# Matmuls on the high rows ahead of those on the low rows in the up products of two expert layers

### What is the reference?

```python
# first layer, two experts for each row
h = np.maximum(x[mask] @ w1[e], 0.0)
out[mask] += top2_w[mask, k, None] * (h @ w2[e])
# second layer, one expert for each row, with a capacity
h = np.maximum(np.einsum('ecd,edf->ecf', disp, w1), 0.0)
y = np.einsum('ecf,efd->ecd', h, w2)
out[i] = gate_w[i] * y[expert_idx[i], pos[i]]
```

### Which lines change?

Up products get a function of their own. It takes, for all four blocks, the two matmuls that read the high rows, then waits for the low rows, then takes the four matmuls that read them. The wait ahead of a tile's up product asks for the high part alone. The down products stay as they are.

```diff
+                def up_product(t, out_ap, weights_at):
+
+                    for b in range(DB):
+                        tile = slice(b * P, (b + 1) * P)
+                        pe.matmul(out_ap, split_x[:, 0, tile], arena[:, bass.ds(weights_at + b * F, 512)],
+                                  start=(b == 0), stop=False)
+                        pe.matmul(out_ap, split_x[:, 0, tile], arena[:, bass.ds(weights_at + DB * F + b * F, 512)],
+                                  start=False, stop=False)
+                    pe.wait_ge(z.x_split, 2 * t + 2)
+                    for b in range(DB):
+                        mm = pe.matmul(out_ap, split_x[:, 1, b * P:(b + 1) * P], arena[:, bass.ds(weights_at + b * F, 512)],
+                                       start=False, stop=(b == DB - 1))
+                    return mm
+
                 def up(t, e):
-                    pe.wait_ge(z.x_split, 2 * t + 2)
+                    pe.wait_ge(z.x_split, 2 * t + 1)
                     pe.wait_ge(w_low, PIECES * (E * s + e) + PIECES // 2)
                     for half in range(2):
-                        product(bank(2 + half, 512), split_x, DB, (e % 2) * BLOCK + half * 512, F).then_inc(z.h_done, 1)
+                        up_product(t, bank(2 + half, 512), (e % 2) * BLOCK + half * 512).then_inc(z.h_done, 1)
```

### Where does the old version spend its time?

The page is one execution under the profiler, slowest core; times in us unless marked ns, Lnnn a source line. Parts: engine busy times, 40 slices in busy tenths (PEclk is TensorE's granted clock), DMA queues, the critical chain, the costliest instruction groups (busy, mean ns, idle before and its releaser), DMA issues.

```text
span 930.3 us, 16761 instructions
## 1 busy us (share of the span) xinstructions
PE 841.4 (90%) x4655; PEld 706.8 (76%) x4656; DVE 535.6 (58%) x978; ACT 374.3 (40%) x630; POOL 568.4 (61%) x383
## 2 busy tenths in 40 slices
PE   4899999999994599999999999999945799999994
PEld 4688888888883488888888888888733578888883
DVE  5888888888885545554454444554417344445551
ACT  2877878778783321321111201111444023443110
POOL 7576675766712788965434434445880887998474
PEclk9999999999997699999999999999967799999998
DMA  7643535344696666854434334345681766676422
GB/s 162 169 116 89 135 104 129 94 136 131 267 413 225 189 231 233 259 182 169 135 119 152 130 130 135 136 135 167 194 271 69 164 211 193 227 242 205 127 99 104
DMA packets 78354, 157.63 MB, mean 169 GB/s; under 512 B 27892, under 2 KB 28660, under 8 KB 75638
## 3 DMA queue, kind: packets, MB, share of 16 engines
q1 hardware_dynamic: 44886, 68.13, 23.9%
q10 hardware_dynamic: 26624, 67.12, 22.4%
q0 software_dynamic: 6816, 22.04, 7.3%
HBM read 107.92 MB, written 49.33 MB: 169 GB/s over the span
## 4 chain that ended last, share of the span: by engine, by line
PE 76%; POOL 9%; issue 5%; DVE 4%; ACT 2%; DMA 2%; ACTq 0%; SPq 0%; POOLq 0%; DVEq 0%
PE banks L1484 15%; PE banks L1486 15%; PE banks L1485 15%; PE banks L1316 5%; POOL arena L807 4%; PE banks L1334 4%; PE banks L1335 4%; PE banks L1499 3%; PE banks L1307 3%; PE banks L1308 3%; PE banks L1284 3%; PE banks L1346 2%; PE banks L1473 2%; POOL tokens_and_shared L332 2%; ACT arena L915 1%
## 5 line engine op out<-in xcount | busy, mean ns | idle before, releaser
L807 POOL TENSOR_TENSOR arena<-raw_ring,arena 128x1024 fp32r<-128x1024 f32 x128 | 303.1, 2399 | 184.1 <-ACT arena L1002 183.4
L1002 ACT ACTIVATE arena<-raw_ring 128x1024 fp32r<-128x1024 f32 x128 | 133.6, 1058 | 408.0 <-PE banks L1486 207.0
L1484 PE MATMUL banks<-arena,split_x 128*128 x352 | 142.8, 406 | 5.3 <-DVE split_x L516 4.4
L1484 PE MATMUL banks<-arena,split_h 128*128 x352 | 141.2, 401 | 3.6 <-DVE split_h L549 3.3
L1486 PE MATMUL banks<-arena,split_x 128*128 x352 | 139.9, 397 | 0.0
L1485 PE MATMUL banks<-arena,split_x 128*128 x352 | 139.5, 396 | 0.0
L1486 PE MATMUL banks<-arena,split_h 128*128 x352 | 137.3, 390 | 0.0
L1485 PE MATMUL banks<-arena,split_h 128*128 x352 | 136.9, 389 | 0.0
L522 DVE TENSOR_SCALAR tokens_and_shared<-banks 128x512 f32<-128x512 f32 x88 | 60.5, 689 | 106.4 <-PE banks L1486 106.4
L1156 DVE TENSOR_TENSOR arena<-banks,arena 128x384 fp32r<-128x384 f32 x192 | 99.0, 542 | 20.3 <-ACT arena L930 20.3
L1150 DVE TENSOR_REDUCE top<-banks 128x1 f32<-128x768 f32 x96 | 91.0, 948 | 20.3 <-PE banks L1308 19.5
(11 more groups left out here) (206 smaller groups left out, 1397.2 us busy)
## 6 DMA issues: line engine op xcount, KB each, us to landing
raw_ring<-in_moe_w ACTq DMA_DIRECT2D x128, 512.0 KB, 4.0
tokens_and_shared<-rows_by_slot SPq DMA_DIRECT2D x38, 256.0 KB, 3.5
rows_by_slot<-arena SPq DMA_DIRECT2D x8, 1024.0 KB
raw_ring<-in_q SPq DMA_DIRECT2D x40, 192.0 KB, 3.6
raw_ring<-in_k SPq DMA_DIRECT2D x40, 192.0 KB, 4.0
results_by_slot<-tokens_and_shared SPq DMA_DIRECT2D x29, 256.0 KB, 3.5
rows_by_slot<-arena SPq DMA_DIRECT2D x5, 1028.0 KB
results_by_slot<-arena SPq DMA_DIRECT2D x5, 1024.0 KB
```

The costliest lines, as they stand in the source:

```text
L807: gp.tensor_tensor(arena[:, lo:lo + PIECE], ring[:, slot * PIECE:(slot + 1) * PIECE], arena[:, hi:hi + PIECE].bitcast(F32), ALU.subtract). ...
L1002: act.activation(arena[:, hi:hi + PIECE], ring[:, slot * PIECE:(slot + 1) * PIECE], ACT.Copy).then_inc(w_high, 1)
L1484: pe.matmul(out_ap, left[:, 0, tile], hi, start=(b == 0), stop=False)
```

### How fast was the old version?

| | us |
|---|---|
| median of 3 runs | 932.22 (930.06 to 934.56) |
| the profiled execution, its own time | 932.25 |
| its span | 930.3 |
| TensorE busy | 841.4 (90%) |
| TensorE weight loads busy (beside the matmuls) | 706.8 (76%) |
| GpSimd busy | 568.4 (61%) |
| VectorE busy | 535.6 (58%) |
| ScalarE busy | 374.3 (40%) |

### Did it help?

The edit hardly moved the run time (+0.28%).

The changed kernel took 934.23 us (median of 21 runs, 930.86 to 938.88) against 932.22 us for the kernel before (median of 21 runs, 928.74 to 934.56). The ratio is 1.0028, with a 95% interval of 1.0016 to 1.0041: slower by 1.5 to 3.8 us, where 2.4 us less had been forecast.

A forecast was written before the change was run, and what follows sets the result against it. TensorE was taken to set the time where the change acts, 90% busy over the span. 932.2 us less 2.9 for four earlier starts plus about 0.5 for addresses and waits gave 929.8 us, between 926.5 and 933.5.

The forecast's parts named there:

- likeliest case: Whole kernel: time stays within 0.5% of the kernel before, chance 0.85; faster by over 0.5% 0.09, slower by over 0.5% 0.06.
- the sign: Whole kernel: the change was forecast to be faster, 929.8 us against 932.2 us before.
- The first term: First and second tile of each expert stage: first matmul starts one VectorE step earlier, four times 0.73 us, 2.9 us off.
- The step that failed: Whole kernel: the earlier starts count where TensorE stands still for split rows, so all 2.9 us come off 932.2.
- The cost put against it: Low matmuls of each tile: address computed again, two 46 ns operations each, plus a wait per half; about 0.5 us in all.
- The strongest way to slower: Up products: address operations and middle wait drain TensorE's queue, 0.09 us for each of 88 halves, 7.9 us; 937.2 us total.

### Why was the prediction wrong?

It gave 929.8 us (926.5 to 933.5) and the kernel took 934.23 us. That the time stays within 0.5% was its likeliest case and held, but the sign was wrong and the range too low by 0.7 us.

**The main cause.** The gain at the start of each layer is handed to a wait that TensorE doesn't set. In both layers, one tile a little further on (the seventh of the first layer, the fourth of the second) is the first to be loaded from the scattered rows in `rows_by_slot`, and that load is issued when GpSimd's scatters have landed. TensorE reaches that tile sooner now and stands for its rows: 1.93 and 4.25 us in the trace of the change, against none and 0.89 us in that of the kernel before. With GpSimd's scatters issued sooner this wait is gone from the traces, the kernel before takes 927.67 us instead of 930.36 on the same chip, and the change takes 926.30 us. So the same edit that costs 1.5 to 3.8 us with the late rows saves 1.6 us without them (0.4 to 2.8; 2.2 us, 1.1 to 3.2, against the new order with the late start).

**The first term, four starts of 0.73 us, 2.9 us in all: right as a local saving.** The second tile of a layer starts 1.21 and 1.36 us sooner after the layer's first transposes, 2.6 us together. The idle times before the four starts fell from 1.75, 0.90, 1.76 and 0.91 us to 1.06, 0.28, 1.04 and 0.25 us.

**The step that failed: that a saving where TensorE stands still is a saving at the end.** The forecast took the four savings off the whole time and looked only at the waits on the line that it changed, at none behind them. The trace of before had the warning. Among the waits of TensorE (total, times, longest) was one of 0.89 us for rows from `rows_by_slot`, in the fourth tile of the second layer:

```profile
PE banks L1473 <- DMA tokens_and_shared<-rows_by_slot: 0.9, 1, 0.9
```

Its timeline at the two tiles that are first loaded from there:

```profile
379.70 0.60 PE L1473 MATMUL banks<-ident,tokens_and_shared 128*128 128x128 f32 x4
...
757.03 0.66 PE L1473 MATMUL banks<-ident,tokens_and_shared 128*128 128x128 f32 x4 [0.89 <-DMA tokens_and_shared<-rows_by_slot]
```

The load for the tile at 379.70 was issued at 375.98 us, 3.7 us earlier, and the median of such loads is 3.5 us from issue to landing, so it had next to no slack. What is saved ahead of a wait on something else only makes that wait longer, once the slack before it is used up.

**Why it is a loss and not merely nothing: in part open.** After a stall the matmuls may run at the lower clock. Stalls of 0.94 us and less kept the granted clock at 1.00. Of six stalls between 1.58 and 1.93 us four were followed by a lower one; all four of 2.5 us and more were, in the 4 us window of the stall or the one behind it. Of four tiles with stalls of 1.72 to 1.93 us, three with a fall to 0.57 or 0.67 took 3.94 to 4.26 us over the period of 12.27, the one at 1.00 2.62 us; less the stalls, the fall costs 1.2 to 1.7 us. That a longer stall has it more often, and that this makes the loss, fits these rows but is argued: with unused matmuls put in ahead of the stall the clock stayed at 1.00 and the time didn't come back (930.69 us against 931.47 for the change on that chip, 0.2 us by the means, 1.1 lower to 0.6 higher). The traces can't give the size. From the first transposes of a layer to the hidden transposes behind the deadline, the first layer took 76.05 us with the late start and 76.34 with the early one, the second 38.25 and 39.91, three traces each. That is 2.0 us more with the early start where 2.6 less had been gained, and near the measured 1.5 to 3.8 us (0 to 2.4 in a second set of runs). But single traces lie up to 4.8 us apart, and the longest of the second layer is the trace of the change first compared, in which GpSimd's own scatter was some 1.4 us late, as in no other trace with that queue; without it that mean is 38.72. That pair overstates the first layer too: two kernels with the late start there stood 1.72 and 1.79 us at the same tile. And timed one layer at a time, the early start cost 0.1 to 3.2 us in the first layer and between 1.9 less and 1.5 more in the second, which the traces would have the other way round.

**The cost put against it: no trace of it.** The forecast allowed 0.5 us for address operations computed again for the low rows, two for each matmul as it read them. They don't exist. Line 1484 of the kernel before has 704 for its 704 matmuls, which is one each. In the changed kernel line 1486, which multiplies the low rows, has none, and each of the four lines that multiply a high part (two of the up product, two of the down product) has 352 for its 352 matmuls. The tile period is 12.27 us in both kernels. The strongest way to slower that was named, a drained queue for 7.9 us, is therefore refuted: with the new order and middle waits and the late start, the time was that of the kernel before, ratio 1.0003 (0.9984 to 1.0021).

### What carries over to other kernels?

Before a saving at one wait is counted, look for the next wait of the same engine on something that it doesn't release, and for events that arrive with no slack; the saving lasts only as far as that. When such a deadline is found, move the deadline: reordering GpSimd's queue so that the scatter ended sooner was worth 2.7 to 3.4 us, more than the change, and made the change pay. A wait seen in one trace says little about its size: here stalls at the same tile of one kernel were 4.25 and 0.42 us in two traces. Look for every user of the late event, since moving one (a fourth tile fetched by token) only showed the next (a result copy that waited for the same scatter).

### What did the runs show of the hardware?

The time from the first to the second tile's first matmul, with the clock low at the start, was 9.5 to 10.9 us with the late start and 8.8 to 10.3 with the early one. So it moves by some 1.4 us between traces with the same start, as much as the change saves in a layer. In the kernel before, the matmuls of the first tile stayed 0.43 us apart until 319.43 us, and were 0.23 us apart from 319.84 us on:

```profile
319.00 0.63 PE L1485 MATMUL banks<-arena,split_x 128*128 x1
319.43 0.57 PE L1486 MATMUL banks<-arena,split_x 128*128 x1
319.84 0.40 PE L1484 MATMUL banks<-arena,split_x 128*128 x1
320.07 0.39 PE L1485 MATMUL banks<-arena,split_x 128*128 x1
```

The Trainium skill, "TensorE: Matmul & The Clock Gate", section "Part 1: The HAM clock gate", says that the number of slow matmuls at a start varies from run to run; the traces agree, by some 1.4 us here. The other surprise is that stalls under 2 us were often enough to bring the clock down: of the six between 1.58 and 1.93 us, four did.
